# Queries and keys loaded two rows a partition, and turned by identity matmuls that write every other bank column

**Trace summary.** The page is one execution under the profiler, slowest core; times in us unless marked ns, Lnnn a source line. Parts: engine busy times, 40 slices in busy tenths (PEclk is TensorE's granted clock), DMA queues, the critical chain, the costliest instruction groups (busy, mean ns, idle before and its releaser), DMA issues.

```text
span 548.2 us, 9181 instructions
## 1 busy us (share of the span) xinstructions
PE 524.7 (96%) x3586; PEld 431.5 (79%) x3586; DVE 216.0 (39%) x563; ACT 200.9 (37%) x411; POOL 211.8 (39%) x186
## 2 busy tenths in 40 slices
PE   3888789999999999999999999999999999999998
PEld 2667668887888788888887888888888888888886
DVE  3676934334443334333333313223444443712212
ACT  1665455445534326344434424251433231500000
POOL 3111663734235738393846566451511102000000
PEclk9998899999999999999999999999999999999999
DMA  9989955322224232222333322312444416634511
GB/s 181 176 167 230 199 121 146 85 67 66 79 98 133 77 117 77 78 78 77 108 117 127 111 78 77 115 39 77 173 173 172 161 56 247 267 135 150 198 74 39
DMA packets 84083, 67.76 MB, mean 124 GB/s; under 512 B 47880, under 2 KB 72712, under 8 KB 82312
## 3 DMA queue, kind: packets, MB, share of 16 engines
q1 hardware_dynamic: 83240, 64.55, 41.1%
q0 software_dynamic: 800, 2.62, 1.2%
HBM read 54.13 MB, written 12.58 MB: 122 GB/s over the span
## 4 chain that ended last, share of the span: by engine, by line
PE 90%; DVE 4%; ACT 3%; issue 1%; DMA 1%; SPq 0%; ACTq 0%; DVEq 0%
PE bank L732 77%; PE bank L738 4%; PE bank L808 3%; PE bank L849 2%; ACT prob L567 1%; PE bank L825 1%; DVE x L1276 1%; PE bank L756 1%; PE bank L760 1%; DVE low L1137 1%; DMA qk_nat<-in_q 1%; PE bank L775 1%; DVE xT L1211 0%; ACT probT L575 0%; DVE kT L1124 0%
## 5 line engine op out<-in xcount | busy, mean ns | idle before, releaser
L732 PE MATMUL bank<-xT,w1s 128*128 128x512 f32 (+1 forms) x588 | 144.0, 390 | 0.0
L732 PE MATMUL bank<-w2s,hs 128*128 128x512 f32 x576 | 142.7, 393 | 0.5 <-DVE hs L1282 0.5
L732 PEld LDWEIGHTS bank<-w2s,hs 128*128 128x128 f32 x576 | 106.7, 188 | 22.6 <-DVE hs L1282 1.0
L732 PEld LDWEIGHTS bank<-xT,w1s 128*128 128x128 f32 x588 | 106.9, 188 | 21.7 <-issue 0.2
L477 POOL TENSOR_TENSOR w1s<-w_raw,w1s 128x512 fp32r<-128x512 f32 x48 | 62.7, 1306 | 145.0 <-ACT w2s L604 144.7
L732 PE MATMUL bank<-zs,tokT 128*128 128x512 f32 x432 | 103.5, 393 | 0.3 <-DVE x L1276 0.3
L732 PEld LDWEIGHTS bank<-zs,tokT 128*128 128x128 f32 x432 | 80.1, 188 | 16.7 <-issue 0.5
L1282 DVE SCALAR_TENSOR_TENSOR hs<-bank,hs 128x512 fp32r<-128x512 f32 x48 | 33.2, 691 | 102.1 <-ACT hs L639 102.1
L639 ACT ACTIVATE hs<-bank 128x512 fp32r<-128x512 f32 x48 | 28.7, 598 | 115.0 <-PE bank L732 115.0
L479 POOL TENSOR_TENSOR w2s<-w_raw,w2s 128x512 fp32r<-128x512 f32 x48 | 64.6, 1346 | 0.0
L567 ACT ACTIVATE prob<-low,row_low 128x120 f32<-128x120 f32 x96 | 30.2, 386 | 50.1 <-DVE row_low L1137 50.1
(11 more groups left out here) (103 smaller groups left out, 525.0 us busy)
## 6 DMA issues: line engine op xcount, KB each, us to landing
w_raw<-in_moe_w_ch SPq DMA_DIRECT2D x96, 256.0 KB, 3.0
tok_split<-tokT SPq DMA_DIRECT2D x6, 1536.0 KB, 5.3
tokT<-tok_split SPq DMA_DIRECT2D x6, 1536.0 KB, 6.5
qk_nat<-in_k SPq DMA_DIRECT2D x16, 192.0 KB, 3.6
qk_nat<-in_q SPq DMA_DIRECT2D x16, 192.0 KB, 4.5
vwin<-in_v SPq DMA_DIRECT2D x16, 176.0 KB
out<-y_out POOLq DMA_DIRECT2D x10, 256.0 KB, 2.9
tok_raw<-in_moe_w_tok_r SPq DMA_DIRECT2D x6, 384.0 KB, 3.2
```

What stands on the lines that cost most here:

```text
L732: mm = pe.matmul(dst, lhs(a), rhs(b), start=first and i == 0, stop=last and i == 2)
```

**Old kernel.**

| what | before |
|---|---|
| time, median of 3 runs | 550.27 us (549.83 to 551.24) |
| the profiled execution: its time, its span | 550.09 us, 548.2 us |
| PE busy, share of the span | 524.7 us, 96% |
| DVE, ACT, POOL busy | 39%, 37%, 39% |
| chain that ended last | PE 90%, DVE 4%, ACT 3%, issue 1%, DMA 1% |
| of that chain, L756 and L760 | 1% each |
| DMA packets | 84083, of them 47880 under 512 B; 67.76 MB |
| mean granted TensorE clock | 0.994 |

**Computes.**

```python
scores_l = scale * np.matmul(q, k.transpose(0, 1, 3, 2))      # kept where |i - j| < 16
scores_s = scale * np.einsum('bhsd,bhnd->bhsn', q, k_sum) + np.log(32)   # k_sum: max over blocks of 32 rows
a = softmax(concat([masked scores_l, scores_s]))
attn_out = np.matmul(a, concat([v, v_sum]))
# then: x + relu(layernorm(x) @ w_ch1) @ w_ch2, and a second layer that mixes tokens and channels
```

**Patch.** Token rows 2p and 2p+1 of a group now lie on one partition p, so that a DMA moves 512 contiguous bytes where it moved 256. The buffer is laid out by tensor, head, group, parity and channel. The two heads are no longer side by side, and each transpose of 128x128 is replaced by two f32 matmuls, one for each head, with 128x64 of queries or keys as weights and the 128x128 identity as the moving operand. Each writes 64 partitions and every second column of the bank, even tokens first and odd tokens second, so the bank ends in the order that it had before.

```diff
-    qk_nat = [at("qk_nat0", [P, 2, ST, 2, DH], F32, 26112), ...
+    qk_nat = [at("qk_nat0", [P, 2, 2, GROUPS, 2, DH], F32, 26112), ...
...
-    q_rows = q.rearrange("b h (t p) d -> p t (b h) d", p=P)
+    q_rows = q.rearrange("b h (g p e) d -> p g (b h) (e d)", p=P, e=2)
...
-    k_rows = k.rearrange("b h (t p) d -> p t (b h) d", p=P)
+    k_rows = k.rearrange("b h (g p e) d -> p g (b h) (e d)", p=P, e=2)
...
-                        sp.dma_start(qk_nat[nat_slot(i)][:, a, :, hh], rows[:, :, 2 * i + hh, :]).then_inc(qk_in[nat_slot(i)], 16)
+                        sp.dma_start(qk_nat[nat_slot(i)][:, a, hh].rearrange("p g e d -> p g (e d)"),
+                                     rows[:, :, 2 * i + hh, :]).then_inc(qk_in[nat_slot(i)], 16)
...
                 for r in range(2):
-                    pe.transpose(to_q[:, r * P:(r + 1) * P], qk_nat[nat_slot(i)][:, 1, 2 * g + r].rearrange("p h d -> p (h d)"), ident[:, :])
+                    for hh in range(2):
+                        pe.matmul(to_q[DH * hh:DH * (hh + 1), r:2 * P:2], qk_nat[nat_slot(i)][:, 1, hh, g, r], ident[:, :], start=True, stop=True)
                 if 1 <= m < TURNED:
                     pe.wait_ge(k_kept, m)
                 for r in range(2):
-                    mm = pe.transpose(to_k[:, r * P:(r + 1) * P], qk_nat[nat_slot(i)][:, 0, 2 * g + r].rearrange("p h d -> p (h d)"), ident[:, :])
+                    for hh in range(2):
+                        mm = pe.matmul(to_k[DH * hh:DH * (hh + 1), r:2 * P:2], qk_nat[nat_slot(i)][:, 0, hh, g, r], ident[:, :], start=True, stop=True)
                 mm.then_inc(qk_turned, 1)
```

More of the change, by code:

```diff
@@ L115, in longformer_block @@
     vblk = at("vblk", [4 * NBLK, BLOCK, DH], F32, XT + 24576)
-    qk_nat = [at("qk_nat0", [P, 2, ST, 2, DH], F32, 26112), at("qk_nat1", [P, 2, ST, 2, DH], F32, 26112 + 6144),
-              at("qk_nat2", [P, 2, ST, 2, DH], F32, XT + 16384), at("qk_nat3", [P, 2, ST, 2, DH], F32, XT + 16384 + 6144)]
+    qk_nat = [at("qk_nat0", [P, 2, 2, GROUPS, 2, DH], F32, 26112), at("qk_nat1", [P, 2, 2, GROUPS, 2, DH], F32, 26112 + 6144),
+              at("qk_nat2", [P, 2, 2, GROUPS, 2, DH], F32, XT + 16384), at("qk_nat3", [P, 2, 2, GROUPS, 2, DH], F32, XT + 16384 + 6144)]
     th_raw = at("th_raw", [P, KD, D], F32, LOW + 49152)
```

**Outcome.** New time over old: 1.0209, so slower.

The changed kernel took 563.56 us (median of 4 runs, 560.40 to 565.33) against 550.05 us for the kernel before: a ratio of 1.0209, 95% interval 1.0159 to 1.0259, so 13.5 us slower. Ratios here leave out executions more than 1.5% above the fastest of the same kernel. The four executions rank with the mean granted clock: 565.33 and 563.78 us at 0.988, 563.34 us at 0.991, 560.40 us at 0.997. The profiled one took 565.33 us with a span of 563.6 us, 15.4 us longer than the span before.

The account below looks back on a forecast made before the run. The prediction took TensorE to bound the kernel where the change acts: 12 us for pairs plus 1 for the clock, minus 3.5 for idle time and 1 for the first queries, made 8.5 us, so 558.5 us, range 553 to 566.

Parts of the forecast that it names:

- the sum of 8.5 us: Whole kernel: 12 us for the pairs plus 1 below full clock, minus 3.5 idle time and 1 earlier first queries.
- The growth of a pair: Query and key turning on TensorE: each pair of transposes made f32 matmuls grows by about 0.25 us; 48 pairs add 12 us.
- the two half-width products overlap: In the turning, half-width tiles of two heads should overlap in twos; without overlap, 0.5 us or more a pair, above 566 us.
- the forecast's 0.43 to 0.60 us for a pair: Turning on TensorE: estimated time of a pair's eight instructions of 128 columns, set between rows for block sums and value products.
- Work below the full clock, 1 us: Turning in stretches below TensorE's full clock, as at 50 to 64 us: adds about 1 us more.
- Idle time giving back 3.5 us: TensorE's idle 2.6 and 4.0 us in the leading stage and the stretch after should take up some 3 to 4 us.
- The first queries 1 us earlier: First load, for which TensorE waits 6.5 us: half as many packets should bring the queries about 1 us earlier.
- The load later on: Loads after the first: fewer packets free only DMA time that nothing on TensorE waits for, so no gain.

**Why the prediction was right, and where its sum was not.**

The direction, the range of 553 to 566 us and the cause were right; the sum of 8.5 us came out at 13.5 us. In the profiled execution, 15.4 us longer, the turning took 12.2 us more of TensorE, its other work 1.7 us more, and its idle time grew by 1.5 us.

**The main cause of the slowdown is the f32 matmul in place of the transpose.** TensorE bounds this part, and each 128x128 transpose, one instruction, became two f32 identity matmuls, four instructions, each on 64 columns of weights. With that alone, on the old load, the kernel took 561.4 us, a ratio of 1.0173 (1.0100 to 1.0247); the whole change had 1.0209 (1.0159 to 1.0259). The turning took 18.1 us of TensorE before and 30.4 us after.

**The growth of a pair: right.** The forecast was about 0.25 us for each of 48 pairs, 12 us, and 1 us more below the full clock. In the leading stage a pair grew from 0.27 to 0.48 us and from 0.31 to 0.54 us, and the turning grew by 12.2 us in all. The forecast that the two half-width products overlap was right too: eight half-width instructions took 0.49 us, where four full-width ones, with both heads in one product, took 0.55 us, so that eight one after the other would take about twice as long. The lower end of the forecast's 0.43 to 0.60 us for a pair does not follow from its rows, though: they scale to 0.53 us (33 ns, four side by side) and 0.60 us (38 ns for 65 columns), and the pairs took 0.48 and 0.54 us. Beside the feed-forward matmuls a step grew by 0.79 us, more than the 0.5 us of two pairs, because the transposes there had been faster (0.36 us for both pairs) than the rows from the leading stage told; both pairs took 1.03 us after. With full-width matmuls the step grew by 0.44 us, so there the splitting by heads brought the other 0.35 us. That the total came so near to 12 us is in part luck: a leading group grew by 0.44 us, less than the 0.5 us forecast, and those beside the feed-forward matmuls by more.

The Trainium skill, Perfetto Trace Analysis, section Transposes, says to use a transpose rather than a standard matmul for a logical transpose; the trace agrees, 0.27 us for a pair against 0.48. The Trainium skill, TensorEngine Tiling (Array Packing), section Restrictions, says that column tiling disables the transpose mode for f32; no run here shows that.

**Work below the full clock, 1 us: near in size, by other rows.** The forecast put this on the turning. What grew was TensorE's other work, by 1.7 us in all: it took 2.1 us less up to the first feed-forward matmul, 3.2 us more from there past the last turning, where the granted clock fell from 1.00 to 0.94, and 0.6 us more after that.

**Idle time giving back 3.5 us: this step failed.** The forecast was that part of TensorE's waits was for work that the turning does not delay. Up to the first feed-forward matmul, idle time was 10.4 us before and 11.4 us after, and 10.1 us with the same matmuls on the old load. Waits for the copied queries in front of the scores did shrink, from 2.2 to 1.2 us, but waits without a releaser grew from 1.2 to 3.6 us. Without the two gaps of 1.59 and 0.96 us that stand in the middle of a group, 8.9 us of idle time would be left, 1.5 us given back, an estimate. Such gaps stood with the new load turned by transposes (1.74 us) and with the matmuls on the old load (0.96 us), and not in the profile before; their cause is open.

**The first queries 1 us earlier: this step failed.** The first turning began at 6.48 us, against 6.51 us before. In the first 7 us the queues moved 1.28 MB in 2590 packets, where they had moved 1.18 MB in 4699: half as many packets brought the bytes little faster. In the profiles of the two kernels with the new load and transposes the first turning began at 5.90 and 6.09 us, so the gain is there at times, but 0.6 us at most. Without these two terms, 3.5 and 1 us, the sum is 13 us, near the 13.5 us measured.

**The load later on: right that it brings no gain here.** Median times from issue to landing fell from 3.6 to 3.2 us for keys and from 4.5 to 3.8 us for queries, and the data queue's share of the DMA engines from 41.1% to 37.4%, yet TensorE never waited for these DMAs after the first. With the new load and transposes the ratios were 1.0026 (0.9974 to 1.0077) and 1.0021 (0.9973 to 1.0069). A small cost is not excluded: the medians of ten executions were 556.9 and 554.3 us, against 550.1 and 549.9 us of the kernel before run beside them. The Trainium skill, DMA: Bandwidth & Descriptors, section Specifications, gives 512 bytes as the least transfer for line rate; the trace agrees as far as the shorter landings go.

**What stays open.** The 2 us between the matmuls alone (561.4 us) and the whole change (563.6 us) are within the spread of the executions. How much of the 13.5 us is the gaps and the clock, and not the matmuls' own time, was not isolated by a run. Two figures put the matmuls' share at 10 to 13 us: 18 leading groups at 0.44 us and 6 steps at 0.79 us give 12.7 us at the full clock, an estimate, and the one execution of the changed kernel with a mean granted clock of 0.997 took 560.40 us, 10.6 us more than the 549.8 us that is the middle of those of the kernel before at 0.997. With matmuls for the queries only the kernel still took 561.2 us. By its pairs that is not half the change but about 10 us of the 12.7, and TensorE stood at half the clock from 17 to 29 us; how the two share it was not separated.

**What to carry to other kernels.**

Before a layout change that makes transfers longer, ask whether the bounding engine waits for those transfers at all, and what the new layout makes that engine do: here it traded DMA time that nobody waited for against 12 us of TensorE. An f32 matmul with the identity cost TensorE about twice the transpose that it replaced in the mixed stage (0.55 us a pair against 0.27), and split by heads nearly three times beside dense matmuls (1.03 us for two pairs against 0.36). Do not count a bounding engine's idle time as room for more work until you know that each wait is for something that this work does not delay.

**What the runs showed of the hardware.**

Writes to every other column of a bank cost no time: pairs of 0.28 and 0.31 us against 0.27 and 0.31 with neighbouring columns.

The stretches at TensorE's lower clock moved with the kernel. Before, a pair still took 0.48 us from start to start at 15.14 us and 0.27 us at 22.62 us; with the whole change a pair ran at half rate (0.85 us) at 8.21 us, at the full rate (0.60 us from first start to last end) at 9.81 us, and at half rate again (0.90 us) at 13.77 us. The clock column reads 1.00 for 6 to 17 us before, where the rows take twice their later time, so there the rows decide. With the new load and transposes a pair still took 0.49 us at 24.10 us and 0.28 us at 28.93 us, while the column reads 1.00 from 17 to 29 us. With matmuls for the queries alone the 1.2 GHz level held from 17 to 29 us (0.50 in the column, 1.05 us for a pair at 21.78 us against 0.59 us at 32.15 us), which holds back up to 6 us of work.
